# Bias tables made by three engines, and the splits of w_in cut into pieces of 256 columns

**Profile.** How to read it: one execution, slowest core, us unless ns; L and a number is a source line. 1 busy time by engine, 2 the same in 40 slices (tenths; PEclk the granted TensorE clock), 3 DMA queues, 4 the chain that set the end, 5 groups by cost and what they waited for, 6 DMA issues and landing times.

```text
span 491.6 us, 8561 instructions
## 1 busy us (share of the span) xinstructions
PE 483.9 (98%) x3320; PEld 412.7 (84%) x3320; DVE 259.6 (53%) x690; ACT 142.8 (29%) x363; POOL 181.8 (37%) x256
## 2 busy tenths in 40 slices
PE   8999999999999999999999999999999999999997
PEld 7778877889999999989888888888888888888885
DVE  7989976676757575761543443344334333433340
ACT  4878873424323232331111111121111112111112
POOL 4689996999991303034999100000000000000000
PEclk9999999999999999999999999999999999999999
DMA  6887651330000000461000000020000002000002
GB/s 193 258 226 223 174 186 45 141 117 2 1 0 1 1 1 1 147 227 55 0 1 0 2 0 0 1 85 1 0 1 0 0 2 86 1 0 2 0 0 87
DMA packets 17212, 27.92 MB, mean 57 GB/s; under 512 B 1489, under 2 KB 8209, under 8 KB 17169
## 3 DMA queue, kind: packets, MB, share of 16 engines
q1 hardware_dynamic: 16352, 26.95, 17.2%
q10 hardware_dynamic: 816, 0.39, 0.3%
HBM read 24.20 MB, written 3.15 MB: 56 GB/s over the span
## 4 chain that ended last, share of the span: by engine, by line
PE 85%; DVE 5%; POOL 5%; ACT 3%; issue 2%; DVEq 0%; ACTq 0%; POOLq 0%
PE bank L680 27%; PE bank L662 26%; PE bank L560 12%; PE bank L587 12%; POOL pr L414 3%; PE bank L519 2%; ACT pr L709 2%; PE bank L502 2%; PE bank L572 2%; PE bank L485 1%; PE bank L600 1%; POOL wil L375 1%; DVE sb L1005 1%; DVE den L1013 1%; DVE stats L1073 1%
## 5 line engine op out<-in xcount | busy, mean ns | idle before, releaser
L1153 DVE TENSOR_SCALAR gw<-bank,acol 128x512 f32<-128x512 f32 x48 | 36.0, 750 | 158.5 <-PE bank L662 158.5
L861 ACT ACTIVATE gh<-gw 128x512 fp32r<-128x512 f32 x48 | 30.4, 633 | 216.3 <-DVE gw L1155 216.3
L662 PE MATMUL bank<-xh,w1h 128*128 128x512 f32 x192 | 74.9, 390 | 0.0
L662 PE MATMUL bank<-xh,w1l 128*128 128x512 f32 x192 | 74.7, 389 | 0.0
L662 PE MATMUL bank<-xl,w1h 128*128 128x512 f32 x192 | 74.7, 389 | 0.0
L680 PE MATMUL bank<-w2h,gh 128*128 128x512 f32 x192 | 74.7, 389 | 0.0
L680 PE MATMUL bank<-w2l,gh 128*128 128x512 f32 x192 | 74.7, 389 | 0.0
L680 PE MATMUL bank<-w2h,gl 128*128 128x512 f32 x192 | 74.7, 389 | 0.0
L587 PE MATMUL bank<-lnh,woh 128*128 128x256 f32 x192 | 54.4, 283 | 0.2 <-issue 0.2
L587 PE MATMUL bank<-lnh,wol 128*128 128x256 f32 x192 | 54.3, 283 | 0.0
L587 PE MATMUL bank<-lnl,woh 128*128 128x256 f32 x192 | 54.3, 283 | 0.0
(11 more groups left out here) (99 smaller groups left out, 816.3 us busy)
## 6 DMA issues: line engine op xcount, KB each, us to landing
w_raw<-in_moe_w_in SPq DMA_DIRECT2D x4, 1024.0 KB, 7.6
w_raw<-in_moe_w_out SPq DMA_DIRECT2D x4, 1024.0 KB, 9.5
vw<-in_v SPq DMA_DIRECT2D x8, 384.0 KB
out<-ostg SPq DMA_DIRECT2D x12, 256.0 KB, 2.1
qT<-in_q SPq DMA_DIRECT2D x7, 384.0 KB, 4.1
kT<-in_k SPq DMA_DIRECT2D x7, 384.0 KB, 5.0
wi_raw<-in_moe_w_in SPq DMA_DIRECT2D x4, 512.0 KB, 4.5
wo_raw<-in_moe_w_out SPq DMA_DIRECT2D x4, 512.0 KB, 4.6
```

The source lines that it names most:

```text
L662: last = nc.tensor.matmul(gps[n % 4], w[:, q, kk, P * c:P * (c + 1)], x, start=(kk == 0 and w is w1h and x is hi), stop=(kk == KD - 1 and ...
L861: nc.scalar.activation(gh[n % GRING][:, :], gw[:, n % 2, :], ACT.Copy).then_inc(gh_ready, 1)
L1153: nc.vector.tensor_scalar(dst, src, 0.0, acol[:, f:f + 1], ALU.min, ALU.mult).then_inc(gneg_done, 1)
```

**Timings so far.**

| | us |
|---|---|
| median of 3 runs (lowest, highest) | 493.89 (493.41, 493.9) |
| the profiled execution's own time | 493.41 |
| its span in the profile | 491.6 |
| busy: TensorE / VectorE / ScalarE / GpSimd | 483.9 / 259.6 / 142.8 / 181.8 |
| shares of the chain that ended last: TensorE / VectorE / GpSimd / ScalarE | 85% / 5% / 5% / 3% |

**Reference program.**

```python
rel = pos[:, None] - pos[None, :]
keep = (pos[None, :] < n_global) | ((rel >= 0) & (rel < n_local))
dist = where(is_global & ~is_local, n_local, abs(rel))
scores = q @ k.T / sqrt(64) - slopes[head] * dist      # slopes = 2 ** -(head + 1)
a = softmax(where(keep, scores, -1e9))
x = (a @ v) as [1536 tokens, 512]
h = x @ w_in                        # [512, 1024]
solu = h * softmax(h)
y = ((solu - mean) / sqrt(var + 1e-6) * g_ln) @ w_out        # [1024, 512]
h2 = y @ w1                         # [512, 2048]
out = (max(h2, 0) + alpha * min(h2, 0)) @ w2                 # [2048, 512]
```

**Patch.** The mask and the distance become one table, `dist`, in which masked places hold a very large number, so that the bias of a head is one product of this table with its slope. ScalarE makes the biases of heads 0 to 3, GpSimd those of 4 and 5, both before the first step, and VectorE those of 6 and 7 behind the maxima of step 1. The splits of w_in are 16 pieces of 256 columns, one behind the multiplications of each of the steps 3 to 18 (8 pieces of 512 columns behind chosen steps before). The first 256 tokens of x are split in four pieces behind steps 18 to 21 (two pieces behind 19 and 20 before). `split` itself stays as it is.

```diff
@@ -72,7 +72,9 @@
     QUARTERS = 4
     QF = F2 // QUARTERS
 
-    SPL = 512
+
+    SPL_IN = 256
+    IN_PIECES = KD * F1 // SPL_IN
     PARTS = 4
     SCALE = float(D) ** -0.5
 
...
@@ -248,6 +252,12 @@
         def regions(u):
 
             return kT[:, u % DEEP, REG:].rearrange("p (r c) -> p r c", c=REG)
+
+        def slope(h):
+
+            return 2.0 ** (-8.0 * (h + 1) / H) / SCALE
+
+        dist = tab[:, 2, :]
 
         def window(n, j):
 
...
@@ -360,8 +370,10 @@
             nc.gpsimd.iota(rel_i[one, 1, WIN + BEFORE[0] + GLOB:TW], pattern=[[1, HALF]], base=0,
                            channel_multiplier=0).then_inc(iota_done, 1)
 
-
-            pool.wait_ge(bias_made, 1)
+            pool.wait_ge(tab_ready, 1)
+            for h in (4, 5):
+                last = nc.gpsimd.tensor_scalar(bias[:, h, :], dist, -slope(h), 1.0, ALU.mult, ALU.mult)
+            last.then_inc(bias_pool, 1)
             nc.gpsimd.iota(g_key_i[:, :], pattern=[[1, S]], base=0, channel_multiplier=0).then_inc(g_iota_done, 1)
             nc.gpsimd.iota(g_part_i[:, :], pattern=[[1, 1]], base=0, channel_multiplier=1).then_inc(g_iota_done, 1)
 
...
@@ -375,7 +387,8 @@
                 nc.gpsimd.tensor_tensor(lo, raw, hi, ALU.subtract).then_inc(ready, 1)
 
             def split_in(n):
-                kk, cols = n // 2, slice(SPL * (n % 2), SPL * (n % 2 + 1))
+                kk, cols = divmod(n, F1 // SPL_IN)
+                cols = slice(SPL_IN * cols, SPL_IN * (cols + 1))
                 pool.wait_ge(wi_in[kk], 16)
                 split(wih[:, kk, cols], wil[:, kk, cols], wi_raw[:, kk, cols], wi_ready)
 
...
@@ -400,6 +413,9 @@
                 pool.wait_ge(w2_in[f * PARTS // K2], 16)
                 split(w2h[:, f, :], w2l[:, f, :], w2_raw[:, f, :], w2_ready)
 
+            def split_x0(kk):
+                split(xh[:, 0, kk, 0:GT], xl[:, kk, 0:GT], xT[:, kk, 0:GT], xs0_ready)
+
             def split_x(g, m):
                 toks = slice(GT * g, GT * (g + 1))
                 part = slice(GT * (g % CPER), GT * (g % CPER + 1))
...
@@ -416,16 +432,15 @@
                 last.then_inc(pn_ready, 1)
 
 
-            IN_AT = {5: 0, 7: 1, 9: 2, 11: 3, 13: 4, 14: 5, 16: 6, 17: 7}
-            X_AT = {19: 0, 20: 1}
+            IN_FROM, X_FROM = 3, 18
             for m in range(STEPS):
                 normalise(m)
-                if m in IN_AT:
-                    split_in(IN_AT[m])
-                if m in X_AT:
+                if IN_FROM <= m < IN_FROM + IN_PIECES:
+                    split_in(m - IN_FROM)
+                if X_FROM <= m < X_FROM + KD:
 
                     pool.wait_ge(x_ready, STEPS // B)
-                    split_x(0, X_AT[m])
+                    split_x0(m - X_FROM)
             for m in range(2):
                 split_x(1, m)
             for n in range(K1):
...
@@ -548,8 +563,10 @@
 
             def up(g, t, parts=range(KD)):
                 if parts[0] == 0:
-                    if t == 0:
-                        pe.wait_ge(xs_ready, 2 * (g + 1))
+                    if t == 0 and g == 0:
+                        pe.wait_ge(xs0_ready, KD)
+                    elif t == 0:
+                        pe.wait_ge(xs_ready, 2 * g)
                     wait(pe, solu_done, 2 * g + t - 1)
                 for kk in parts:
                     at0 = GT * (g % CPER) + P * t
...
@@ -616,7 +633,7 @@
                 if m == STEPS - 2:
 
                     pe.wait_ge(max_done, 4 * m)
-                    pe.wait_ge(wi_ready, 2 * KD)
+                    pe.wait_ge(wi_ready, IN_PIECES)
                     up(0, 0, parts=range(0, 2))
                 if m == STEPS - 1:
                     up(0, 0, parts=range(2, 4))
...
@@ -650,7 +667,7 @@
 
                 g, f = divmod(n, K2)
                 if f == 0:
-                    pe.wait_ge(xs_ready, 2 * GROUPS + 2 * CPER * (g + 1))
+                    pe.wait_ge(xs_ready, 2 * (GROUPS - 1) + 2 * CPER * (g + 1))
                 if g == 0 and f % (K2 // QUARTERS) == 0:
                     pe.wait_ge(w1_ready, 2 * (f // (K2 // QUARTERS) + 1))
 
...
@@ -783,6 +800,11 @@
             with act.If(general == 1):
                 with act.Fori(0, PAIRS) as u:
                     general_pair(u)
+            act.wait_ge(tab_ready, 1)
+            for h in range(4):
+                last = nc.scalar.activation(bias[:, h, :], dist, ACT.Copy, scale=-slope(h))
+                if h % 2:
+                    last.then_inc(bias_act, 1)
             def b_exp(g, t):
                 act.wait_ge(nmx_ready, 2 * g + t + 1)
 
...
@@ -976,29 +998,33 @@
 
             def tables():
 
-                near, dist, mask = (tab[:, n, :] for n in range(3))
-                r, gpos, nl, ng = rel_i[:, 0, :], rel_i[:, 1, :], lim[:, 0:1], lim[:, 1:2]
+                near, far_off, r, gpos = tab[:, 0, :], tab[:, 1, :], rel_i[:, 0, :], rel_i[:, 1, :]
+                nl, ng = lim[:, 0:1], lim[:, 1:2]
                 dve.wait_ge(iota_done, 4)
 
                 nc.vector.scalar_tensor_tensor(near, r, -float(2 ** 20), r, ALU.mult, ALU.max)
                 limits()
-                step(nc.vector.tensor_scalar(far[:, :], gpos, ng, -MASKED, ALU.is_ge, ALU.mult))
-                nc.vector.tensor_scalar(dist, near, nl, None, ALU.min)
-                step(nc.vector.scalar_tensor_tensor(mask, near, nl, far[:, :], ALU.is_ge, ALU.mult))
-
-            def bias_of(hp):
-
-                dist, mask = tab[:, 1, :], tab[:, 2, :]
-                for h in (2 * hp, 2 * hp + 1):
-
-                    slope = 2.0 ** (-8.0 * (h + 1) / H) / SCALE
-                    last = nc.vector.scalar_tensor_tensor(bias[:, h, :], dist, -slope, mask, ALU.mult, ALU.add)
-                last.then_inc(bias_made, 1)
+                step(nc.vector.tensor_scalar(far[:, :], gpos, ng, MASKED, ALU.is_ge, ALU.mult))
+                step(nc.vector.scalar_tensor_tensor(far_off, near, nl, far[:, :], ALU.is_ge, ALU.mult))
+
+                nc.vector.scalar_tensor_tensor(dist, near, nl, far_off, ALU.min, ALU.add).then_inc(tab_ready, 1)
+
+            def last_bias():
+                for h in (H - 2, H - 1):
+                    last = nc.vector.tensor_scalar(bias[:, h, :], dist, -slope(h), None, ALU.mult)
+                last.then_inc(bias_dve, 1)
 
             def maxes(n):
                 u, i = divmod(n, TILES)
                 dve.wait_ge(s_done, n // 2 + 1)
-                dve.wait_ge(bias_made, min(u, H // 2 - 1) + 1)
+                if n % TILES == 0 and u < H // 2:
+
+                    if u < 2:
+                        dve.wait_ge(bias_act, u + 1)
+                    elif u == 2:
+                        dve.wait_ge(bias_pool, 1)
+                    else:
+                        dve.wait_ge(bias_dve, 1)
                 wait(dve, exp_done, n - RING + 1)
                 c0 = WIN if i == 0 else 0
                 for j in range(2):
...
@@ -1040,7 +1066,6 @@
             nc.vector.memset(pr[:, :].rearrange("p (n c) -> p n c", c=PLACE)[:, :, 0:ZEROS], 0.0)\
                 .then_inc(zeros_ready, 1)
             tables()
-            bias_of(0)
             dve.wait_ge(sums_set, 1)
             dve.wait_ge(route_ready, 1)
             general = dve.value_load(route[0:1, 0:1], min_val=0, max_val=1)
...
@@ -1109,8 +1134,8 @@
             for m in range(STEPS):
                 maxes(2 * m)
                 maxes(2 * m + 1)
-                if m + 1 < H // 2:
-                    bias_of(m + 1)
+                if m == 1:
+                    last_bias()
                 if m >= LAG_V:
                     evac_x(m - LAG_V)
                 if m >= LAG_T:
```

More of the change, by code:

```diff
@@ L223, in attention_then_two_mlps @@
         zeros_ready, pt_zeros_ready = sem("zeros_ready"), sem("pt_zeros_ready")
-        tab_step, bias_made, sums_set = sem("tab_step"), sem("bias_made"), sem("sums_set")
+        tab_step, sums_set = sem("tab_step"), sem("sums_set")
+        tab_ready, bias_act, bias_pool, bias_dve = sem("tab_ready"), sem("bias_act"), sem("bias_pool"), sem("bias_dve")
         glob_ready = sem("glob_ready")
@@ L231, in attention_then_two_mlps @@
         wi_ready, wo_ready, w1_ready, w2_ready = sem("wi_ready"), sem("wo_ready"), sem("w1_ready"), sem("w2_ready")
-        xs_ready, h_done, nmx_ready, e_done = sem("xs_ready"), sem("h_done"), sem("nmx_ready"), sem("e_done")
+        xs0_ready, xs_ready, h_done, nmx_ready, e_done = sem("xs0_ready"), sem("xs_ready"), sem("h_done"), sem("nmx_ready"), sem("e_done")
         rstd_ready, bden_ready, binv_ready, solu_done = sem("rstd_ready"), sem("bden_ready"), sem("binv_ready"), sem("solu_done")
```

**Effect.** Slower: a run takes 1.2% more time than it did.

The changed kernel takes 499.94 us on the median (499.88 to 500.13, 4 runs) beside 493.88 us before (493.41 to 493.9): a ratio of 1.0125, 95% interval 1.011 to 1.014. It is 6.06 us slower. The profiled execution took 499.88 us; its span is 498.1 us instead of 491.6 us.

The account below looks back on a forecast made before the run. GpSimd's multiplications and splits were taken to bound the kernel until w_in's first product, then TensorE alone. Step 13 at 46.5 us, eight steps, lag and norm 21 put w_in likeliest at 70.4 us, 0.6 us earlier: 493.3 us, range 491.6 to 494.8.

Parts of the forecast that it names:

- GpSimd needs about 2.60 us per step: it just fits the rate: Steps 3 to 21: with half pieces at about 1.05 us each, GpSimd keeps pace but can't quickly make up an extra piece.
- The stall near 32 us: Steps 7 and 8 lie 3.81 us apart; if smoother splits remove this, w_in's start falls by up to 1.2 us.
- The path: GpSimd's multiplications and splits bound 47 to 71 us, then TensorE alone; the end moves by what w_in's start moves.
- The head: Before step 3, moving VectorE's bias builds off the path saves about 0.5 us once; ScalarE's and GpSimd's shares fit into waits.
- The sum without the lock: Step 13's multiplications at 46.5 us, eight steps of 2.60 to 2.76 us, 0.5 us lag, 2.6 us for norm 21.
- The strongest way to the other side: Half piece 1.25 us, GpSimd 2.80 us in 19 steps, w_in at 73.6 us, kernel 496.5 us; slower by over 0.2%: 0.16.

**Why the prediction was wrong.**

The forecast was 493.3 us (491.6 to 494.8), with w_in's first product at about 70.4 us. Measured were 499.94 us and 76.17 us.

**The main cause.** In the changed kernel VectorE's tensor_scalar on the sums of a step (5 numbers per partition) and GpSimd's subtraction in the split don't run at once. The shorter cast (0.40 us for 256 columns, 0.61 us for 512) starts the subtraction 0.11 to 0.14 us ahead of the tensor_scalar, which then lasts until the subtraction ends: 0.62 to 0.65 us instead of 0.17 us. The reciprocal and GpSimd's next multiplications wait behind it, GpSimd idles 0.35 us, and every step with a piece takes 3.05 us. With that one instruction as a reduction (and without the 1e-9 that it added), and nothing else changed, most steps took 2.77 us, w_in started at 71.68 us instead of 76.17 us, and the kernel took 495.69 us instead of 499.94 us. The Trainium skill, page SBUF — State Buffer, section Who interferes with whom, has this as an exclusive lock: a VectorE tensor_scalar in a 2-port mode and a GpSimd instruction share one pair of ports, whichever starts first keeps it to its end, and tensor_reduce stays out of it on trn2. The traces agree in the times, 0.62 to 0.65 us for the one form, 0.15 us in the midst of a subtraction for the other; the mode itself and the ports no view shows.

**The step that failed: "GpSimd needs about 2.60 us per step: it just fits the rate".** That took the step as the longest of the engines' own times, 2.60 us for GpSimd and 2.76 us for TensorE. It is longer than each, because one small instruction ties VectorE's chain to GpSimd's: 3.05 us. So the multiplications of step 13, put at 46.5 us, came at 48.91 us, and w_in's first product, put at 70.4 us, at 76.17 us. What shows best that GpSimd's load isn't the reason: with 0.2 us more of idle work put on GpSimd between cast and subtraction, the kernel became 3.5 us faster (496.42 us), since the tensor_scalar was then over before the subtraction.

**The stall near 32 us was read the wrong way round.** The prediction hoped that smoother splits would remove it (up to 1.2 us). It was this lock: the tensor_scalar took 1.20 us there and ended with the subtraction of 512 columns. Its row stands in the chain of waits of the kernel before. The change removed the one long stall and put a short one of nearly half a microsecond into each of 16 steps.

**The clock was not in the sum.** With w_in late, TensorE waited 2.50 us for it (0.37 us before), its granted clock fell to 0.50, from 2.4 to 1.2 GHz, and the first 12 products took 4.32 us instead of 3.00 us. 16 idle transposes in that wait gave 1.17 us back (498.77 us). Of the 6.46 us that the whole loss measures in the profiles, this is 1.32 us and the later start of w_in 5.14 us.

**What was right.** The path: the prediction let the end move by what w_in's start moves, and from the first product's end on the distance between the two kernels does stay at 6.5 us. The head: the multiplications of step 3 came 0.77 us earlier (0.5 us forecast); but with the new biases alone, and the pieces as before, the kernel took 493.55 us beside 493.44 us, since the tensor_scalar then met two whole subtractions instead of one. The sum without the lock: w_in's start was put between 70.4 and 71.7 us, and with the reduction it came at 71.65 to 71.68 us. It came at the upper end: most steps took 2.77 us, near TensorE's own 2.76 us and not 2.60 us, and a piece of 256 columns took 1.15 us with its gap (1.05 us assumed). With the reduction and 12 idle transposes in TensorE's wait, so without the lock and without the slow clock, the kernel took 494.08 us, 0.65 us more than before; that is inside the forecast range, though not at its likeliest value.

**The strongest way to the other side** was GpSimd's load: a half piece that costs 1.25 us and a kernel of 496.5 us. The half piece costs 1.15 us, and the load wasn't it.

**What to carry to other kernels.**

When two engines' instructions meet, the page's busy times don't tell how long a step gets: look for a small instruction whose longest duration is several times its median (here 1.20 us and 0.17 us before the change), and see which instruction of the other engine ends when it ends. Then ask, of any change in sizes, whether it shifts the start of the one ahead of the other, and prefer a form that doesn't meet it at all. And where a change delays TensorE's next long stretch of work, allow for what a lower clock may cost behind the wait (here 1.32 us).

**What was not expected of the hardware.**

- An instruction on five elements per partition that normally takes 0.17 us took up to 1.26 us where it met a GpSimd subtraction of 512 columns, and mostly 0.60 to 0.65 us with one of 256 columns. It met GpSimd's multiplications too: in the changed kernel, at 69.27 us, it took 0.27 us and ended 0.03 us after them.
- Behind a wait of 2.50 us TensorE's clock was at 1.2 GHz. The length of the wait alone doesn't tell whether and when it falls: with 2.15 us (the sum by a reduction) and with 2.75 us (a memset put between cast and subtraction) it stayed at 2.4 GHz in the profiled runs, and with 2.48 us (the new pieces with the old biases) it fell only after the first six products. Other runs of the first two kernels had a mean clock of 0.997 and were 1.6 to 1.9 us slower; their waits aren't shown. What decides it stays open. With transposes put into the wait all 14 runs, of two kernels, had a mean clock of 0.999 to 1.0.
- Half of a GpSimd piece costs more than half: cast 0.40 us and subtraction 0.73 us for 256 columns, 0.61 us and 1.27 us for 512.
